# Attention scores in plain float32, each head on its own 64 rows of the array

## The chip, the cores and the metric

The kernel runs on one core of a Trainium2 chip. Its time is the device time of one execution in microseconds (us), as the median of several runs. TensorE (PE in the profile, its weight loads PEld) multiplies matrices out of SBUF into PSUM, VectorE (DVE) and ScalarE (ACT) do elementwise work, SP issues most of the DMA transfers. Each engine works through its own instructions in order, and semaphores order the engines among each other.

## The reference

Three stages follow each other, all in float32. The first is a retention (an attention with decay and without softmax) over 4 batches, 8 heads, 768 positions and a head size of 64:

```python
gamma = 1.0 - 2.0 ** (-5.0 - np.arange(H))
for t in range(S):
    state = gamma * state + outer(k[:, :, t], v[:, :, t])
    y[:, :, t] = q[:, :, t] @ state / sqrt(D)
```

Its output, 3072 tokens of 512, goes through `g(x @ w_in) @ w_out` (512 to 2048 to 512), where g(h) is 0 below -1, h above 1 and (h + 1)^2 / 4 between, and then through `((x @ w1) * (x @ w2)) @ w3 @ w_out2`, 512 to 1024 to 512.

## The kernel before

Tokens are cut into 6 tiles of 512, and a tile into 4 chunks of 128 positions, so that a batch is 6 chunks. The products with weights run in "split" form: each operand stands in SBUF as a high part (a cast to float32r) and a low part (what the cast left), and a product is three matmuls, high by high, high by low and low by high (`PASSES`). ScalarE makes the high part, VectorE subtracts it for the low part.

**Retention by chunks.** Within a chunk the sum over earlier positions is a product of scores: k times q for each head, masked to the causal triangle, times v with its decay (`v_dec`). What came before the chunk enters through a state of 64 by 64 for each head. A chunk has three stages, and each of the four engines has a function for each stage:

- "split": SP has loaded q transposed, k transposed, k and v. ScalarE casts q (each half of the 128 partitions, so each of the two heads of a pair, by itself, line 529) and k (line 532) into `q_parts` and `k_parts`. VectorE makes `v_dec` (line 662) and the low parts of q (line 668) and k (line 672), whose end releases `qk_split`. `q_parts` holds a pair of heads as [128 rows, 2 heads x 128 columns] with zeros in the other head's rows, so that one matmul over all 128 rows gives the scores of both heads side by side.
- "scores": TensorE waits for `qk_split` and runs 3 matmuls of 256 columns for each of the 4 pairs of heads, two pairs into each of two PSUM banks `attn_ps` (line 337). VectorE multiplies by the mask into `probs` (line 681).
- "out": TensorE waits for `probs` and adds, in plain float32, the state's part (line 354, 4 matmuls of 128 rows and 128 columns, not in a batch's first chunk), the new state (line 361, 8 matmuls, a head each, into one half of the partitions) and the scores times `v_dec` (line 365, 8 matmuls, likewise). It uses the same two banks. VectorE scales (line 696) and updates the state, ScalarE and VectorE split the result into `x_parts`.

**What it runs beside.** Layer 1 of tile T has 16 steps j. TensorE does "up" for step j (12 matmuls of 512 columns, line 386), "down" for step j - 2 (12 matmuls, line 404) and then the stages of tile T + 1's attention that stand at j in `ATTN_AT`: "split" at 0, 4, 8 and 11, "scores" at 2, 6, 10 and 13, "out" at 4, 8, 11 and 15. The first tile's attention has no layer 1 beside it: it runs between the 16 halves of the "fold", the product w3 @ w_out2 that is made once (line 421), in places given by `ATTN_AFTER_HALF`. The fold runs while the weights arrive in pieces through 4 staging buffers. SP loads a piece once VectorE has split the piece four before it (line 257), and the loads of the first chunks stand between the pieces in SP's order (`CHUNK_IN_ROW`). Layer 2 follows layer 1 of all tiles, without attention.

`k_raw`, the transposed k as it was loaded, lies in `attn_work` and is single, so SP waits for the split of the chunk before it loads the next (line 272). q, k and v have two buffers, by the chunk's parity.

Of the kernel before, what the change touches and what calls it, by code (L numbers as in the profile page):

```python
# [6 lines left out]
F32 = mybir.dt.float32  # L7
F32R = mybir.dt.float32r
ACT = mybir.ActivationFunctionType

P = 128
BATCH, HEADS, SEQ, HD = 4, 8, 768, 64
# [3 lines left out]
CHUNK = 128  # L16
# [4 lines left out]
PAIRS = HEADS // 2  # L21
KD = D // P
J1, J2 = FF1 // P, FF2 // P
HI, LO = 0, 1

PASSES = [(HI, HI), (HI, LO), (LO, HI)]
# [59 lines left out]
def retention_two_layers(nc, q_t, k_t, k, v, w_in, w_out, w1, w2, w3_t, w_out2, consts_d, out):  # L86
# [3 lines left out]
    with ctx:  # L90
        def sb(name, shape, dt=F32):
            return ctx.enter_context(nc.sbuf_tensor(name, shape, dt))

        def sem(name):
            return ctx.enter_context(nc.semaphore(name))
# [12 lines left out]
        qkv = sb("qkv", [P, 2, 3, D])  # L108


        q_parts = sb("q_parts", [P, 2, PAIRS, 2, CHUNK], F32R)
        k_parts = sb("k_parts", [P, 2, PAIRS, CHUNK], F32R)
        attn_work = sb("attn_work", [P, 2 * KD * TILE])
        consts = sb("consts", [P, HEADS + CHUNK + PAIRS + PAIRS * CHUNK])
        vdecay = consts[:, 0:HEADS]
        causal = consts[:, HEADS:HEADS + CHUNK]
# [4 lines left out]


        state = attn_work[:, 0:512].rearrange("p (a e) -> p a e", a=PAIRS)
        k_raw = attn_work[:, 512:1024].rearrange("p (a s) -> p a s", a=PAIRS)
        v_dec = attn_work[:, 1024:1536]
        probs = attn_work[:, 1536:2560].rearrange("p (a h s) -> p a h s", a=PAIRS, h=2)
        y_sb = attn_work[:, 2560:3072].rearrange("p (a s) -> p a s", a=PAIRS)
# [13 lines left out]
        def bank(name):  # L141
            return ctx.enter_context(nc.psum_tensor(name, [P, 512], F32))
        h_ps = [bank(f"h_ps{n}") for n in range(2)]
        attn_ps = [bank(f"attn_ps{n}") for n in range(2)]
# [4 lines left out]
        qkv_loaded = [sem(f"qkv_loaded{n}") for n in range(2)]  # L149
# [5 lines left out]
        zeroed = sem("zeroed")  # L155
        w_hi = sem("w_hi")
        w_split = sem("w_split")
        qk_hi = sem("qk_hi")
        qk_split = sem("qk_split")
        scores_done = sem("scores_done")  # L160
        probs_ready = sem("probs_ready")
        attn_done = sem("attn_done")
# [75 lines left out]
        def chunk_no(T, c):  # L238
            return CHUNKS * T + c
# [8 lines left out]
        def _(sp):  # L248
# [10 lines left out]
            def load_chunk(n):  # L259
                parity = n % 2  # L260
                batch, place = n // CPB, n % CPB * CHUNK
                rows = slice(place, place + CHUNK)
                if n >= 2:
                    sp.wait_ge(attn_done, n - 1)
                for m, src in ((1, k), (2, v)):
                    sp.dma_start(qkv[:, parity, m, :], src[batch].rearrange("s h d -> s (h d)")[rows, :]  # L266
                                 ).then_inc(qkv_loaded[parity], 16)
                for src, dst in ((q_t, qkv[:, parity, 0, :].rearrange("p (a s) -> p a s", a=PAIRS)),
                                 (k_t, k_raw)):
                    if src is k_t and n > 0:  # L270
                        sp.wait_ge(qk_split, n)
                    sp.dma_start(dst, src[batch].rearrange("(a h) d s -> (h d) a s", h=2)[:, :, rows]  # L272
                                 ).then_inc(qkv_loaded[parity], 16)

# [17 lines left out]
            for n in range(NSTAGE + EXTRA, len(FIRST_PIECES)):  # L292
                load_piece(n)
            load_chunk(0)
            for row in range(J2):
                for n in ROW_PIECES[row]:
                    load_piece(n)
                if row == min(CHUNK_IN_ROW):
                    sp.wait_ge(w_split, NSTAGE + 3)
                if row in CHUNK_IN_ROW:  # L300
                    load_chunk(CHUNK_IN_ROW[row])

            for j in range(J1):
                for n in FIRST_TILE_PIECES[j]:
                    load_piece(n)
                if j in CHUNK_IN_FIRST_TILE:
                    load_chunk(CHUNK_IN_FIRST_TILE[j])
# [22 lines left out]
        def _(pe):  # L330
            def attn_scores(T, c):


                pe.wait_ge(qk_split, chunk_no(T, c) + 1)
                for a in range(PAIRS):
                    for k_part, q_part in PASSES:
                        last = nc.tensor.matmul(attn_ps[a // 2][:, a % 2 * 2 * P:(a % 2 + 1) * 2 * P],  # L337
                                                k_parts[:, k_part, a, :],
                                                q_parts[:, q_part, a, :, :].rearrange("p h s -> p (h s)"),
                                                start=((k_part, q_part) == PASSES[0]),  # L340
                                                stop=((k_part, q_part) == PASSES[-1]))
                last.then_inc(scores_done, 1)

            def attn_out(T, c):
# [24 lines left out]
                last.then_inc(attn_done, 1)  # L369

            attn_stage = {"split": lambda T, c: None, "scores": attn_scores, "out": attn_out}

            def up(T, j):
# [132 lines left out]
        def _(act):  # L506
# [10 lines left out]

                nc.scalar.copy(piece_slot(n)[:, HI, :], raw).then_inc(w_hi, 1)

            def attn_split(T, c):  # L520

                n = chunk_no(T, c)
                parity = n % 2
                act.wait_ge(qkv_loaded[parity], 64 * (n // 2 + 1))
                if n > 0:
                    act.wait_ge(scores_done, n)
                for h in range(2):
                    rows = slice(HD * h, HD * h + HD)
                    nc.scalar.copy(q_parts[rows, HI, :, h, :],
                                   qkv[rows, parity, 0, :].rearrange("p (a s) -> p a s", a=PAIRS)  # L530
                                   ).then_inc(qk_hi, 1)
                nc.scalar.copy(k_parts[:, HI, :, :], k_raw).then_inc(qk_hi, 1)

            def attn_out(T, c):

                act.wait_ge(y_scaled, chunk_no(T, c) + 1)
                nc.scalar.copy(x_parts[:, T % 2, HI, :, c * CHUNK:(c + 1) * CHUNK], y_sb[:, :, :]).then_inc(x_hi, 1)

            attn_stage = {"split": attn_split, "scores": lambda T, c: None, "out": attn_out}

            def gate_step(T, j):

# [105 lines left out]
        def _(dve):  # L648
# [5 lines left out]
            def attn_split(T, c):  # L654

                n = chunk_no(T, c)
                parity = n % 2
                if n == 0:
                    dve.wait_ge(consts_loaded, 16)
                dve.wait_ge(qkv_loaded[parity], 64 * (n // 2 + 1))  # L660

                nc.vector.tensor_tensor(v_dec.rearrange("p (h d) -> p h d", h=HEADS),
                                        qkv[:, parity, 2, :].rearrange("p (h d) -> p h d", h=HEADS),
                                        vdecay.unsqueeze(2).to_broadcast([P, HEADS, HD]), ALU.mult)
                for h in range(2):
                    rows = slice(HD * h, HD * h + HD)
                    dve.wait_ge(qk_hi, 3 * n + h + 1)
                    nc.vector.tensor_tensor(q_parts[rows, LO, :, h, :],  # L668
                                            qkv[rows, parity, 0, :].rearrange("p (a s) -> p a s", a=PAIRS),
                                            q_parts[rows, HI, :, h, :].bitcast(F32), ALU.subtract)  # L670
                dve.wait_ge(qk_hi, 3 * n + 3)
                nc.vector.tensor_tensor(k_parts[:, LO, :, :], k_raw, k_parts[:, HI, :, :].bitcast(F32),  # L672
                                        ALU.subtract).then_inc(qk_split, 1)

            def attn_scores(T, c):

                dve.wait_ge(scores_done, chunk_no(T, c) + 1)
                if c == 0 and T >= 2:
                    dve.wait_ge(x1_stored, 16 * (T - 1))
                for b in range(2):  # L680
                    last = nc.vector.tensor_tensor(probs[:, 2 * b:2 * b + 2, :, :].rearrange("p a h s -> p (a h) s"),
                                                   attn_ps[b][:, :].rearrange("p (a s) -> p a s", a=4),
                                                   causal.unsqueeze(1).to_broadcast([P, 4, CHUNK]), ALU.mult)
                last.then_inc(probs_ready, 1)

            def attn_out(T, c):
# [25 lines left out]
                if 0 < in_batch < CPB - 1:  # L712
                    dve.wait_ge(state_added, (CPB - 1) * batch_no + in_batch + 1)
                    nc.vector.tensor_tensor(state, state, decay.to_broadcast([P, PAIRS, P]), ALU.mult)

            attn_stage = {"split": attn_split, "scores": attn_scores, "out": attn_out}

            def gate_step(T, j):
# [44 lines left out]
                empty_x1(T, attention)  # L763

            nc.vector.memset(half[:, :], 0.5)
            for h in range(2):
                nc.vector.memset(q_parts[HD * h:HD * h + HD, :, :, 1 - h, :].bitcast(F32), 0.0)
            nc.vector.memset(state, 0.0).then_inc(zeroed, 1)
            dve.wait_ge(zeroed, 1)

# [76 lines left out]
```

## Time and profile before

| | us |
|---|---|
| median of 3 runs (1069.21 to 1070.55) | 1070.19 |
| the profiled execution | 1069.93 |
| its span in the trace | 1068.1 |
| TensorE matmuls busy | 1054.3 |
| TensorE weight loads busy | 877.9 |
| VectorE busy | 494.8 |
| ScalarE busy | 313.6 |

The rows come from one profiled execution. Busy time of an engine is the union of its instructions. Matmuls overlap each other, so that a group of matmuls is best timed by the chain of waits, in which each piece ends where the next begins. In a group of instructions, "x" is their number, then come busy time and the mean length of one. A wait names what released it.

### The profile page before, as it was taken

Reading aid. Unit: us, or ns where it says so; the run is one execution under the profiler, and the core shown is the slowest. Engines: PE = TensorE matmul, PEld = TensorE weight load, DVE = VectorE, ACT = ScalarE, POOL = GpSimd, SP = SyncE. Lnnn points to the kernel's source line nnn. Section 1 sums busy time; section 2 is a strip of 40 time slices with the busy share of each in tenths; the row PEclk is TensorE's granted clock in tenths of the full one; section 3 lists DMA queues with packets and bytes.
Section 4 is the critical chain, followed back from the end, with each engine's and each line's share of the span. In section 5 each row is a group of like instructions: output and inputs, shape, how many; then the busy total and the mean of one; then the engine's idle time right before and its main releaser. Section 6 shows DMA issues by size and latency. Waiting matters only on the chain.

```text
span 1068.1 us, 12767 instructions
## 1 busy us (share of the span) xinstructions
PE 1054.3 (99%) x5376; PEld 877.9 (82%) x5376; DVE 494.8 (46%) x764; ACT 313.6 (29%) x521; POOL 0.2 (0%) x4
## 2 busy tenths in 40 slices
PE   6999999999999999999999999999999999999998
PEld 5788888888888888888888888888888888888886
DVE  6658765655555565655574656222222222212212
ACT  5435433322322232323232444212112221112111
POOL 0000000000000000000000000000000000000000
PEclk9999999999999999999999999999999999999999
DMA  8654422111211121211120340202002020010101
GB/s 264 205 184 127 136 84 79 40 40 41 79 40 40 40 79 41 61 48 51 40 80 1 109 138 29 79 1 79 1 1 79 1 79 1 20 60 1 40 0 40
DMA packets 73354, 68.28 MB, mean 64 GB/s; under 512 B 3536, under 2 KB 52688, under 8 KB 73296
## 3 DMA queue, kind: packets, MB, share of 16 engines
q1 hardware_dynamic: 68976, 59.07, 17.8%
q10 hardware_dynamic: 4320, 8.39, 2.1%
q8 instruction: 42, 0.69, 0.3%
q14 instruction: 16, 0.13, 0.0%
HBM read 52.76 MB, written 14.68 MB: 63 GB/s over the span
## 4 chain that ended last, share of the span: by engine, by line
PE 95%; DMA 2%; DVE 2%; SPq 1%; issue 0%; ACT 0%; DVEq 0%
PE h_ps L386 25%; PE acc_ps L404 25%; PE acc_ps L486 12%; PE h_ps L463 12%; PE attn_ps L463 12%; PE attn_ps L337 3%; PE attn_ps L365 2%; PE attn_ps L354 2%; PE h_ps L421 1%; DMA stage<-in_w_in 1%; PE attn_ps L361 1%; DMA attn_work<-in_k_t 1%; SPq L257 1%; DVE q_parts L668 0%; SPq L266 0%; SPq L272 0%
## 5 line engine op out<-in xcount | busy, mean ns | idle before, releaser
L386 PE MATMUL h_ps<-x_parts,slots_a 128*128 128x512 f32 x1152 | 277.4, 391 | 0.0
L404 PE MATMUL acc_ps<-g_parts,slots_b 128*128 128x512 f32 x1152 | 276.3, 390 | 0.0
L404 PEld LDWEIGHTS acc_ps<-g_parts,slots_b 128*128 128x128 f32 x1152 | 215.9, 188 | 45.5 <-issue 0.9
L386 PEld LDWEIGHTS h_ps<-x_parts,slots_a 128*128 128x128 f32 x1152 | 213.8, 188 | 45.7 <-issue 2.6
L793 DVE TENSOR_TENSOR gate<-gate,attn_ps 128x512 f32<-128x512 f32 x48 | 33.0, 687 | 256.5 <-PE attn_ps L463 256.5
L463 PE MATMUL h_ps<-x_parts,slots_a 128*128 128x512 f32 x576 | 138.4, 389 | 0.0
L463 PE MATMUL attn_ps<-x_parts,slots_a 128*128 128x512 f32 x576 | 138.4, 389 | 0.0
L486 PE MATMUL acc_ps<-slots_b,g_parts 128*128 128x512 f32 x576 | 137.4, 389 | 0.0
L486 PEld LDWEIGHTS acc_ps<-slots_b,g_parts 128*128 128x128 f32 x576 | 108.1, 188 | 22.4
L463 PEld LDWEIGHTS h_ps<-x_parts,slots_a 128*128 128x128 f32 x576 | 108.1, 188 | 22.4
L463 PEld LDWEIGHTS attn_ps<-x_parts,slots_a 128*128 128x128 f32 x576 | 108.1, 188 | 22.4
L553 ACT CAST g_parts<-gate 128x512 fp32r<-128x512 f32 x96 | 59.5, 620 | 204.8 <-PE acc_ps L404 129.1
L729 DVE TENSOR_TENSOR g_parts<-gate,g_parts 128x512 fp32r<-128x512 f32 x96 | 66.5, 692 | 102.9 <-ACT g_parts L553 102.9
L724 DVE SCALAR_TENSOR_TENSOR gate<-gate 128x512 f32<-128x512 f32 x96 | 66.2, 690 | 101.1 <-ACT gate L548 101.1
L548 ACT ACTIVATE gate<-h_ps,half 128x512 f32<-128x512 f32 x96 | 66.0, 688 | 127.2 <-PE h_ps L386 127.1
L626 ACT COPY gate<-h_ps 128x512 f32<-128x512 f32 x48 | 28.2, 587 | 159.3 <-PE h_ps L463 159.3
L630 ACT CAST g_parts<-gate 128x512 fp32r<-128x512 f32 x48 | 29.8, 620 | 140.4 <-DVE gate L793 140.4
L727 DVE TENSOR_TENSOR gate<-gate,h_ps 128x512 f32<-128x512 f32 x96 | 65.9, 687 | 3.3
L421 PE MATMUL h_ps<-slots_b 128*128 128x512 f32 x192 | 49.2, 412 | 6.3 <-DVE slots_b L651 6.3
L421 PEld LDWEIGHTS h_ps<-slots_b 128*128 128x128 f32 x192 | 37.5, 200 | 15.4 <-DVE slots_b L651 7.0
L795 DVE TENSOR_TENSOR g_parts<-gate,g_parts 128x512 fp32r<-128x512 f32 x48 | 33.2, 692 | 32.9 <-ACT g_parts L630 32.9
L337 PEld LDWEIGHTS attn_ps<-q_parts,k_parts 128*128 128x128 f32 x288 | 37.4, 191 | 6.6 <-DVE k_parts L672 5.1
(48 smaller groups left out, 541.7 us busy)
## 6 DMA issues: line engine op xcount, KB each, us to landing
qkv<-in_k SPq DMA_DIRECT2D x24, 256.0 KB, 2.7
qkv<-in_v SPq DMA_DIRECT2D x24, 256.0 KB, 3.0
qkv<-in_q_t SPq DMA_DIRECT2D x24, 256.0 KB, 3.7
attn_work<-in_k_t SPq DMA_DIRECT2D x24, 256.0 KB, 2.9
x_scratch<-attn_work ACTq DMA_DIRECT2D x6, 1024.0 KB, 4.4
attn_work<-x_scratch SPq DMA_DIRECT2D x6, 1024.0 KB, 5.6
stage<-in_w_out SPq DMA_DIRECT2D x19, 256.0 KB, 3.5
stage<-in_w_in SPq DMA_DIRECT2D x16, 256.0 KB, 4.2
```

The lines of the kernel that those rows point to most:

```text
L337: last = nc.tensor.matmul(attn_ps[a // 2][:, a % 2 * 2 * P:(a % 2 + 1) * 2 * P], k_parts[:, k_part, a, :], q_parts[:, q_part, a, :, :].rea ...
L386: last = nc.tensor.matmul(h_ps[j % 2][:, 0:TILE], slots_a[:, j, w, kc * P:(kc + 1) * P], x_parts[:, T % 2, x, kc, :], start=(kc == 0 and ( ...
L404: last = nc.tensor.matmul(acc_ps[m][:, 0:TILE], slots_b[:, j, w, m * P:(m + 1) * P], g_parts[:, j % 2, x, :], start=(j == 0 and (w, x) == ...
L421: last = nc.tensor.matmul(h_ps[row % 2][:, :], w3_slot(row, jc // 4)[:, w, jc % 4 * P:(jc % 4 + 1) * P], out2_slot(jc)[:, x, :], start=(jc ...
L463: last = nc.tensor.matmul(bank_[:, 0:TILE], weights[:, w, kc * P:(kc + 1) * P], x_parts[:, T % 2, x, kc, :], start=(kc == 0 and (w, x) == ...
L486: last = nc.tensor.matmul(acc_ps[m][:, :], g_parts[:, j % 2, x, m * P:(m + 1) * P], slots_b[:, j, w, :], start=(j == 0 and (x, w) == PASSE ...
L548: nc.scalar.activation(gate[:, j % 2, :], h_ps[j % 2][:, 0:TILE], ACT.Relu, bias=half[:, 0:1], scale=0.5).then_inc(relu_done, 1)
L553: nc.scalar.copy(g_parts[:, j % 2, HI, :], gate[:, j % 2, :]).then_inc(g_hi, 1)
L724: nc.vector.scalar_tensor_tensor(out=r, in0=r, scalar=1.0, in1=r, op0=ALU.min, op1=ALU.mult).then_inc(squared, 1)
L727: nc.vector.tensor_tensor(r, r, h_ps[j % 2][:, 0:TILE], ALU.max).then_inc(g_done, 1)
L729: nc.vector.tensor_tensor(g_parts[:, j % 2, LO, :], r, g_parts[:, j % 2, HI, :].bitcast(F32), ALU.subtract).then_inc(g_split, 1)
L795: nc.vector.tensor_tensor(g_parts[:, j % 2, LO, :], p, g_parts[:, j % 2, HI, :].bitcast(F32), ALU.subtract).then_inc(p_split, 1)
```

## The change

The scores are computed by plain float32 matmuls out of the loaded q and k, without parts. A head's matmul reads its own 64 partitions of k and q and writes 128 columns of its own bank: the first head of each pair goes to bank 0 and the second to bank 1. `q_parts`, `k_parts`, ScalarE's casts and VectorE's subtractions for them, and the two clears of `q_parts` at the start go. `k_raw` becomes a tile of its own with two buffers, and SP's wait before its load goes. The scores wait for `v_decayed`, which the multiplication for `v_dec` releases. ScalarE has no "split" stage left. The mask reads a bank for each head in place of a bank for each two pairs.

```diff
@@ -108,8 +108,7 @@
         qkv = sb("qkv", [P, 2, 3, D])
 
 
-        q_parts = sb("q_parts", [P, 2, PAIRS, 2, CHUNK], F32R)
-        k_parts = sb("k_parts", [P, 2, PAIRS, CHUNK], F32R)
+        k_raw = sb("k_raw", [P, 2, PAIRS, CHUNK])
         attn_work = sb("attn_work", [P, 2 * KD * TILE])
         consts = sb("consts", [P, HEADS + CHUNK + PAIRS + PAIRS * CHUNK])
         vdecay = consts[:, 0:HEADS]
@@ -121,7 +120,6 @@
 
 
         state = attn_work[:, 0:512].rearrange("p (a e) -> p a e", a=PAIRS)
-        k_raw = attn_work[:, 512:1024].rearrange("p (a s) -> p a s", a=PAIRS)
         v_dec = attn_work[:, 1024:1536]
         probs = attn_work[:, 1536:2560].rearrange("p (a h s) -> p a h s", a=PAIRS, h=2)
         y_sb = attn_work[:, 2560:3072].rearrange("p (a s) -> p a s", a=PAIRS)
@@ -155,8 +153,7 @@
         zeroed = sem("zeroed")
         w_hi = sem("w_hi")
         w_split = sem("w_split")
-        qk_hi = sem("qk_hi")
-        qk_split = sem("qk_split")
+        v_decayed = sem("v_decayed")
         scores_done = sem("scores_done")
         probs_ready = sem("probs_ready")
         attn_done = sem("attn_done")
@@ -266,9 +263,7 @@
                     sp.dma_start(qkv[:, parity, m, :], src[batch].rearrange("s h d -> s (h d)")[rows, :]
                                  ).then_inc(qkv_loaded[parity], 16)
                 for src, dst in ((q_t, qkv[:, parity, 0, :].rearrange("p (a s) -> p a s", a=PAIRS)),
-                                 (k_t, k_raw)):
-                    if src is k_t and n > 0:
-                        sp.wait_ge(qk_split, n)
+                                 (k_t, k_raw[:, parity, :, :])):
                     sp.dma_start(dst, src[batch].rearrange("(a h) d s -> (h d) a s", h=2)[:, :, rows]
                                  ).then_inc(qkv_loaded[parity], 16)
 
@@ -331,14 +326,15 @@
             def attn_scores(T, c):
 
 
-                pe.wait_ge(qk_split, chunk_no(T, c) + 1)
+                n = chunk_no(T, c)
+                parity = n % 2
+                pe.wait_ge(v_decayed, n + 1)
                 for a in range(PAIRS):
-                    for k_part, q_part in PASSES:
-                        last = nc.tensor.matmul(attn_ps[a // 2][:, a % 2 * 2 * P:(a % 2 + 1) * 2 * P],
-                                                k_parts[:, k_part, a, :],
-                                                q_parts[:, q_part, a, :, :].rearrange("p h s -> p (h s)"),
-                                                start=((k_part, q_part) == PASSES[0]),
-                                                stop=((k_part, q_part) == PASSES[-1]))
+                    for h in range(2):
+                        rows = slice(HD * h, HD * h + HD)
+                        last = nc.tensor.matmul(attn_ps[h][:, a * P:(a + 1) * P], k_raw[rows, parity, a, :],
+                                                qkv[rows, parity, 0, a * P:(a + 1) * P],
+                                                start=(a == 0), stop=True, skip_group_check=True)
                 last.then_inc(scores_done, 1)
 
             def attn_out(T, c):
@@ -517,26 +513,12 @@
 
                 nc.scalar.copy(piece_slot(n)[:, HI, :], raw).then_inc(w_hi, 1)
 
-            def attn_split(T, c):
-
-                n = chunk_no(T, c)
-                parity = n % 2
-                act.wait_ge(qkv_loaded[parity], 64 * (n // 2 + 1))
-                if n > 0:
-                    act.wait_ge(scores_done, n)
-                for h in range(2):
-                    rows = slice(HD * h, HD * h + HD)
-                    nc.scalar.copy(q_parts[rows, HI, :, h, :],
-                                   qkv[rows, parity, 0, :].rearrange("p (a s) -> p a s", a=PAIRS)
-                                   ).then_inc(qk_hi, 1)
-                nc.scalar.copy(k_parts[:, HI, :, :], k_raw).then_inc(qk_hi, 1)
-
             def attn_out(T, c):
 
                 act.wait_ge(y_scaled, chunk_no(T, c) + 1)
                 nc.scalar.copy(x_parts[:, T % 2, HI, :, c * CHUNK:(c + 1) * CHUNK], y_sb[:, :, :]).then_inc(x_hi, 1)
 
-            attn_stage = {"split": attn_split, "scores": lambda T, c: None, "out": attn_out}
+            attn_stage = {"split": lambda T, c: None, "scores": lambda T, c: None, "out": attn_out}
 
             def gate_step(T, j):
 
@@ -661,26 +643,17 @@
 
                 nc.vector.tensor_tensor(v_dec.rearrange("p (h d) -> p h d", h=HEADS),
                                         qkv[:, parity, 2, :].rearrange("p (h d) -> p h d", h=HEADS),
-                                        vdecay.unsqueeze(2).to_broadcast([P, HEADS, HD]), ALU.mult)
-                for h in range(2):
-                    rows = slice(HD * h, HD * h + HD)
-                    dve.wait_ge(qk_hi, 3 * n + h + 1)
-                    nc.vector.tensor_tensor(q_parts[rows, LO, :, h, :],
-                                            qkv[rows, parity, 0, :].rearrange("p (a s) -> p a s", a=PAIRS),
-                                            q_parts[rows, HI, :, h, :].bitcast(F32), ALU.subtract)
-                dve.wait_ge(qk_hi, 3 * n + 3)
-                nc.vector.tensor_tensor(k_parts[:, LO, :, :], k_raw, k_parts[:, HI, :, :].bitcast(F32),
-                                        ALU.subtract).then_inc(qk_split, 1)
+                                        vdecay.unsqueeze(2).to_broadcast([P, HEADS, HD]), ALU.mult).then_inc(v_decayed, 1)
 
             def attn_scores(T, c):
 
                 dve.wait_ge(scores_done, chunk_no(T, c) + 1)
                 if c == 0 and T >= 2:
                     dve.wait_ge(x1_stored, 16 * (T - 1))
-                for b in range(2):
-                    last = nc.vector.tensor_tensor(probs[:, 2 * b:2 * b + 2, :, :].rearrange("p a h s -> p (a h) s"),
-                                                   attn_ps[b][:, :].rearrange("p (a s) -> p a s", a=4),
-                                                   causal.unsqueeze(1).to_broadcast([P, 4, CHUNK]), ALU.mult)
+                for h in range(2):
+                    last = nc.vector.tensor_tensor(probs[:, :, h, :],
+                                                   attn_ps[h][:, :].rearrange("p (a s) -> p a s", a=PAIRS),
+                                                   causal.unsqueeze(1).to_broadcast([P, PAIRS, CHUNK]), ALU.mult)
                 last.then_inc(probs_ready, 1)
 
             def attn_out(T, c):
@@ -763,8 +736,6 @@
                 empty_x1(T, attention)
 
             nc.vector.memset(half[:, :], 0.5)
-            for h in range(2):
-                nc.vector.memset(q_parts[HD * h:HD * h + HD, :, :, 1 - h, :].bitcast(F32), 0.0)
             nc.vector.memset(state, 0.0).then_inc(zeroed, 1)
             dve.wait_ge(zeroed, 1)
```

## Rows read from the trace of the kernel before

**Rows 1.** The page's first part: busy us, share of the span, instructions.

```profile
...
PE 1054.3 (99%) x5376; PEld 877.9 (82%) x5376; DVE 494.8 (46%) x764; ACT 313.6 (29%) x521; POOL 0.2 (0%) x4
...
```

**Rows 2.** Waits of TensorE: line waited for, us in total, times, longest us.

```profile
...
PE h_ps L421 <- DVE slots_b L651: 6.3, 2, 5.8
PE attn_ps L337 <- DVE k_parts L672: 3.5, 2, 2.1
```

**Rows 3.** One stretch: busy us of PE, PEld, DVE, ACT, POOL; clock; DMA.

```profile
...
51.30:672.00 620.70, 620.70 (x3419) 520.43 (x3420) 373.66 (x581) 211.16 (x349) 0.00 (x0) 1.00 0.22 70
...
```

**Rows 4.** The chain of waits, 178 to 192 us: start us, us, what.

```profile
...
186.21 1.43 PE attn_ps L337 x12
187.64 2.75 PE h_ps L386 x12
...
```

**Rows 5.** The chain of waits, 196 to 212 us.

```profile
...
198.55 0.89 PE attn_ps L354 x8
199.44 0.61 PE attn_ps L361 x16
200.05 0.88 PE attn_ps L365 x16
200.93 2.95 PE h_ps L386 x12
...
206.60 2.72 PE h_ps L386 x12
...
```

**Rows 6.** Groups of TensorE instructions by line and shape: count, busy us, mean ns.

```profile
...
L365 PE MATMUL attn_ps<-attn_work 128*64 128x128 f32 x384 | 25.3, 274 | 0.0
...
L354 PE MATMUL attn_ps<-qkv,attn_work 128*128 128x128 f32 x160 | 21.0, 274 | 0.0
L354 PEld LDWEIGHTS attn_ps<-qkv,attn_work 128*128 128x128 f32 x160 | 20.9, 191 | 1.6
L365 PEld LDWEIGHTS attn_ps<-attn_work 128*64 128x64 f32 x384 | 20.6, 137 | 0.5
...
```

**Rows 7.** Groups by line and shape, VectorE's split and mask.

```profile
...
L668 DVE TENSOR_TENSOR q_parts<-qkv,q_parts 64x512 fp32r<-64x512 f32 x48 | 32.8, 683 | 0.3
L681 DVE TENSOR_TENSOR attn_work<-attn_ps,consts 128x512 f32<-128x512 f32 x48 | 30.8, 684 | 1.7 <-PE attn_ps L337 1.2
...
L672 DVE TENSOR_TENSOR k_parts<-attn_work,k_parts 128x512 fp32r<-128x512 f32 x24 | 16.6, 693 | 0.3
...
```

**Rows 8.** Timeline, 0 to 45 us: start us, us, instructions, idle before, releaser.

```profile
...
4.32 1.29 DVE L651 TENSOR_TENSOR slots_b<-stage,slots_b 128x512 fp32r<-128x512 f32 x2 [0.57 <-ACT slots_b L518]
...
17.50 0.69 DVE L662 TENSOR_TENSOR attn_work<-qkv,consts 128x512 f32<-128x512 f32 x1 [1.92 <-DMA attn_work<-in_k_t]
...
20.25 1.69 PE L337 MATMUL attn_ps<-q_parts,k_parts 128*128 128x256 f32 x12 [2.09 <-DVE k_parts L672]
...
35.94 1.69 PE L337 MATMUL attn_ps<-q_parts,k_parts 128*128 128x256 f32 x12 [1.37 <-DVE k_parts L672]
...
```

**Rows 9.** The chain of waits, 0 to 75 us.

```profile
...
18.20 0.59 DVE q_parts L668
...
33.88 0.59 DVE q_parts L668
...
35.89 0.61 DVE slots_b L651
...
39.02 5.51 DMA stage<-in_w_in
...
48.59 0.60 DVE attn_work L662
...
51.25 1.70 PE attn_ps L337 x12
...
```

**Rows 10.** Waits of SP's queue.

```profile
...
SPq L266 <- PE attn_ps L365: 290.1, 20, 20.6
...
SPq L272 <- DVE k_parts L672: 122.6, 20, 13.2
...
```

## The prediction

> **What bounds the kernel now.** I read the busy shares first. TensorE's matmul row is busy for 1054.3 us of a span of 1068.1 us, VectorE for 46% and ScalarE for 29% [rows 1]. A busy matmul row can hide slack, since matmuls overlap, so I read next for what TensorE waits: in the whole span it waits for others for 9.8 us, 6.3 us of it at the first fold matmuls and 3.5 us at the scores' matmul, line 337, for the split of k [rows 2]. Both are over before the scores of the third chunk begin: from 51.30 us to 672.00 us, the end of layer 1, the matmul row is busy for 620.70 us of 620.70 us at a granted clock of 1.00, VectorE for 373.66 us [rows 3]; behind that layer no attention is left. So the end moves by two things only: by how much sooner or later the third chunk's scores start, and by how long TensorE takes for the scores of the 22 chunks from there on. Work that goes from ScalarE or VectorE after 51 us is worth nothing by itself.
>
> The place of the change in steady state is one group of matmuls between a "down" and an "up" step. In the chain such a group of line 337, 12 matmuls, takes 1.43 us, 119 ns each, and the "up" step behind it takes 2.75 us where one behind a "down" step takes 2.72 us [rows 4, 5]. The scores of a chunk so cost 1.43 + 0.03 = 1.46 us of the path.
>
> **What replaces it.** Per chunk 12 matmuls of 256 columns on all 128 rows become 8 matmuls of 128 columns in plain float32, four for each half of the rows. The trace has plain float32 already, in the attention's second stage: line 354 runs 4 matmuls in a chunk and the chain shows 8 there, line 365 runs 8 and the chain shows 16 [rows 5]. Each plain float32 matmul is thus two pairs of weight load and matmul, and the new scores are 16 pairs a chunk where there were 12.
>
> What a pair costs is the open question, and two rows bound it. Line 354 uses the whole array: 0.89 us for 8 pairs, 111 ns a pair. Line 365 also has 128 columns, but its two heads go to two halves of the array's columns: 0.88 us for 16 pairs, 55 ns a pair [rows 5]. One of its matmuls still takes 274 ns, as line 354's does [rows 6], so the pitch has halved because two halves run at once. No row shows two halves of the array's rows at work. If they run at once too, 16 pairs cost 0.88 us; if not, 16 x 0.111 = 1.78 us. I take 0.88 us: the new loop has line 365's order (pair, then head), each head stands on its own half in the same way, and the two heads write to different banks.
>
> Going in and out of a divided array is not free. Line 361, the first divided group, has 16 pairs of 64 columns; at half of line 365's columns these should take 0.44 us, and they take 0.61 us [rows 5]: 0.17 us for the entry. Its weight loads have 64 columns (137 ns, as line 365's); the scores' have 128 (191 ns in line 354, 54 ns more) [rows 6], and the first of them is not hidden, so I take 0.17 + 0.06 = 0.23 us, rounded up. The exit is in the "up" step behind line 365: 2.95 us against 2.72 us, 0.23 us [rows 5]. Today's scores pay neither beyond the 0.03 us. The bounds of both together are 0.03 us, if splitting the rows needs no such pause, and 0.46 us, if it costs as much as splitting the columns, which I take since that is the nearest row.
>
> The Trainium skill has the pause as a rule, in "TensorEngine Tiling (Array Packing)", Key Properties: a change of tiling mode, not just of tile, drains TensorE. It says so of row tiling as well, for which no row here stands; with it the scores cost 0.88 + 0.46 us, without it 0.88 + 0.03 us.
>
> Together: 0.88 + 0.46 = 1.34 us against 1.46 us, 0.12 us a chunk, and 22 x 0.12 = 2.6 us.
>
> **The work taken from ScalarE and VectorE.** A chunk loses three casts on ScalarE and, behind them, three subtractions on VectorE (two of 683 ns, one of 693 ns, 2.06 us) [rows 7]. After 51 us TensorE hides all of it. Before, it is on the path. For the first chunk TensorE sits idle for 2.09 us until the k subtraction is done; the decay of v, the new release, which by the diff waits for nothing but the loads, ends at 17.50 + 0.69 = 18.19 us, and the idle time began at 20.25 - 2.09 = 18.16 us [rows 8]. So 2.0 us of this wait go. For the second chunk it is idle for 1.37 us before 35.94 us [rows 8]; there the decay of v ends at 33.88 us, and 2.0 us of subtractions follow it [rows 9].
>
> What is late next? TensorE comes to the second scores at 35.94 - 1.37 - 2.0 - 0.1 = 32.4 us. The decay of v would be ready at 33.88 us if nothing upstream moved, so up to 1.5 us of idle time could stay; the subtractions of the first chunk, in the chain from 18.20 us on [rows 9], also go from the path to the next weights' splits, which can pull this in by up to 2 us. The DMA queue limits that, since the weights wait for their own transfers. For the third chunk TensorE now starts at 51.25 us, with hardly a wait, at the end of the k subtraction; the decay of v there ends at 48.59 + 0.60 = 49.19 us [rows 9]. Behind the second chunk's subtractions stands the split of the weight at 35.89 us, and behind that SP's load and the transfer at 39.02 us that the chain follows [rows 9]; these start up to 2.0 us sooner. The decay of v for the third chunk then ends at 47.2 us or before. TensorE by its own work could be there at 51.25 - 2.09 - 1.37 - 2 x 0.12 = 47.5 us. The ends are 49.2 us (nothing upstream moves) and 47.5 us (everything does), a gain of 2.0 to 3.7 us; I take 3.2 us, as the way through the second chunk's subtractions is in the chain itself.
>
> **The rest costs nothing that I can find.** The mask's two multiplies (684 ns) [rows 7] only change which bank each reads and keep their 512 elements. k's transposed chunk gets two buffers, so SP no longer waits for the split: it waited 122.6 us there and 290.1 us at line 266 for the second stage's end [rows 10]; the first wait goes, the second takes over, and nothing on TensorE waited for either. Four DMAs a chunk stay, with the same sizes. The score matmuls wait for the decay of v, behind VectorE's earlier steps, but that is issued two steps ahead of the scores (stage 0 against 2) and earlier than the k subtraction that it replaces. If this cover were gone, a chunk would pay at most the 0.68 us of that one multiply. Two start-up clears of q's parts also go; VectorE's first weight split, at 4.32 us, waited for ScalarE and not for them [rows 8], so I count nothing.
>
> **The sum.** 3.2 us at the start and 2.6 us over 22 chunks are 5.8 us. The profiled execution took 1069.93 us (span 1068.1 us and 1.8 us around it), 0.3 us under the median of 1070.19 us, so the sum gives 1064.1 us, and by the median 1064.4 us; I say 1064.2 us.
>
> **The rivals.**
>
> 1. Row halves run at once and the switch is free (or nearly): 0.88 + 0.03 = 0.91 us, 0.55 us saved a chunk, 22 x 0.55 = 12.1 us and 3.7 us at the start: 1054 us. For it: today's scores show only 0.03 us at the exit when the shape changes. Against it: both ends of the column-split stage show a pause.
>
> 2. Slower, one mechanism: the two heads' pairs do not overlap, because each 128-column weight load into a half of the rows takes its turn. Then 16 pairs take 1.78 us, with the pauses 2.24 us, 0.78 us more a chunk: 22 x 0.78 = 17.2 us less 1.6 us at the start (3.2 us less two chunks' extra 0.8 us): about 1085.5 us. It decides from a pitch of some 64 ns a pair on ((1.46 - 0.46) / 16 = 0.0625 us), if the pauses are as I take them. For it: a load of 128 columns takes 54 ns longer than one of 64 [rows 6], so line 365's overlap was seen with loads of half the columns. Against it: line 361 has 16 loads of 64 columns in 0.61 us, entry included [rows 5]; at 54 ns each in turn they would need 0.86 us, so loads of two column halves do overlap.
>
> The Trainium skill speaks to this in "TensorE: Matmul & The Clock Gate", LDWEIGHTS: a load's time goes by its columns, and fewer rows don't shorten it. By that each head's load costs as much as a full one, which is this rival if they take turns; the trace agrees on the columns (191 against 137 ns) and shows nothing on the rows.
>
> 3. Milder form of the same: the array is not divided at all for 64 rows, the 16 pairs go one after the other without pauses: 1.78 + 0.03 = 1.81 us, 0.35 us more a chunk, 7.7 us, less 2.5 us at the start: 1075 us. For it: line 354's 111 ns pitch; against it as above.
>
> 4. The pauses are longer than for columns, some 0.1 us each way: the gain of 2.6 us becomes a loss of 1.8 us, with the start's 3.2 us a time near 1068.7 us, no change that can be told.
>
> **How the numbers follow.** My forecast has a chance of 0.60, with its own range 1061 to 1067 us (start 2.0 to 3.7 us, pauses 0.3 to 0.5 us). Rival 1 has 0.13, rival 2 0.12, rival 3 0.08, rival 4 0.07. The range of 8 in 10 reaches from rival 1 to rival 3, 1054 to 1076 us, and leaves out rival 2. About 0.2% (2.1 us) is what a measurement can tell from no change: faster is the forecast and rival 1 and a little of rival 4, 0.74; within it, most of rival 4, 0.06; slower, rivals 2 and 3, 0.20.
>
> **What would show it.** In the chain the scores' group of 16 should read some 1.1 us (0.88 us and the entry), and the "up" step behind it 2.95 us instead of 2.75 us. A group near 1.8 us or above means no overlap; an "up" step at 2.75 us means no pause. TensorE's wait at the scores should fall from 3.5 us to under 1.5 us and the third chunk's scores should start near 48 us instead of 51.25 us. From there the chain must be TensorE alone again; if another engine stands in it, the prediction is wrong in what bounds the kernel.

## The result

The changed kernel took 1063.05 us (median of 4 runs, 1062.75 to 1063.15) against 1069.94 us before (4 runs): a ratio of 0.9934, with a 95% interval of 0.9921 to 0.9948. That is 6.9 us faster, where 5.8 us were forecast. The profiled execution took 1063.07 us, its span is 1061.2 us.

The page's first part of the changed kernel stands in the first block, the waits of TensorE (line waited for, us in total, times, longest us) in the second:

```profile
PE 1049.7 (99%) x5472; PEld 864.7 (81%) x5472; DVE 446.6 (42%) x690; ACT 273.9 (26%) x449; POOL 0.2 (0%) x4
```

```profile
PE h_ps L417 <- DVE slots_b L633: 6.3, 2, 5.9
PE attn_ps L335 <- DVE attn_work L644: 1.9, 2, 1.4
```

Against [rows 1, 2]: VectorE lost 48 us of work and ScalarE 40 us, but the end moved by 6.9 us, since TensorE stays busy for 99%. The wait at the scores fell from 3.5 to 1.9 us; 6.3 us at the first fold matmuls stayed. The place of the change in steady state, in the chain of waits (start us, us, what):

```profile
179.49 2.72 PE acc_ps L400 x12
182.21 1.09 PE attn_ps L335 x16
183.30 2.95 PE h_ps L382 x12
```

Here 16 pairs take 1.09 us where 12 took 1.43 us, and the "up" step behind them rose from 2.75 to 2.95 us [rows 4]. So a chunk's scores cost 1.09 + 0.23 = 1.32 us instead of 1.46 us. The groups by line and shape say how the 16 pairs fit into 1.09 us:

```profile
L335 PE MATMUL attn_ps<-qkv,k_raw 64*128 64x128 f32 x384 | 27.9, 285 | 1.9 <-DVE attn_work L644 1.9
...
L335 PEld LDWEIGHTS attn_ps<-qkv,k_raw 64*128 64x128 f32 x384 | 23.3, 187 | 10.5 <-issue 7.7 <-DVE attn_work L644 2.8
```

A load on 64 rows takes 187 ns, about as long as one on 128 rows (191 ns), and a matmul 285 ns on average [rows 6]. Neither got cheaper by having half the rows. 8 pairs of line 354 took 0.89 us, and 16 of these take 0.88 us plus the entry: two are under way at once.

The start, in the chain and in the timeline (there with the idle time before, and its releaser):

```profile
3.67 5.97 DMA qkv<-in_w_t
...
13.69 6.18 DMA stage<-in_w_t
...
23.15 6.26 DMA stage<-in_w_in
...
30.08 0.69 DVE slots_a L633
30.77 0.60 DVE attn_work L669
...
32.17 0.69 DVE x_parts L683
32.87 0.61 DVE attn_work L644
33.52 1.16 PE attn_ps L335 x16
34.68 5.67 PE h_ps L417 x24
...
48.40 1.09 PE attn_ps L335 x16
```

```profile
18.11 1.16 PE L335 MATMUL attn_ps<-qkv,k_raw 64*128 64x128 f32 x16 [0.49 <-DVE attn_work L644]
...
33.52 1.16 PE L335 MATMUL attn_ps<-qkv,k_raw 64*128 64x128 f32 x16 [1.42 <-DVE attn_work L644]
```

The first chunk's scores wait 0.49 us instead of 2.09 us, the second's still 1.42 us [rows 8]. From 33.52 us on the chain is TensorE alone until the last matmul; the third chunk's scores start at 48.40 us instead of 51.25 us [rows 9].

These are the waits of one execution, and they shift from one execution of the kernel to the next. The same kernel was profiled twice more, in e5 and in e8. In e5 TensorE does not wait at the scores at all, in e8 it waits longer than here. The first line is the third chunk's scores in e5, the other two are the wait and the third chunk's scores in e8:

```profile
48.44 1.09 PE attn_ps L335 x16
```

```profile
PE attn_ps L335 <- DVE attn_work L644: 2.9, 2, 1.7
```

```profile
49.41 1.09 PE attn_ps L335 x16
```

The times follow the third chunk's start: 1063.07 us here, 1063.03 us in e5 and 1064.05 us in e8. So the wait at the scores by itself is no measure of the gain, and the start's share of it is known to about 1 us.

**Where the 6.9 us are.** 2.85 us lie before the third chunk's scores. The 22 chunks from there on give 22 x 0.14 = 3.1 us. The third chunk's group had been 1.70 us instead of 1.43 us before, because it started just behind a wait, like the first two groups, which took 1.69 us [rows 8, 9]: 0.3 us. That makes 6.2 us, and the chain confirms it: layer 2 begins at 666.26 us instead of 672.50 us, as these two lines of the kernel after and the kernel before show.

```profile
666.26 1.81 PE h_ps L459 x8
```

```profile
672.50 1.59 PE h_ps L463 x7
```

The other 0.6 us of the span come after the last matmul: SP's wait for the last stores took 1.8 us instead of 2.4 us in these two executions. Nothing in the change touches it.

### The profile page after: what moved, and what is told of

It is laid out like the page before. It is cut to its first block, busy times and chain, and to the rows that moved or that the text cites. A ratio compares the mean times of both kernels' runs of the same rounds, so it can differ in the third digit from the quotient of the medians.

```text
span 1061.2 us, 12790 instructions
## 1 busy us (share of the span) xinstructions
PE 1049.7 (99%) x5472; PEld 864.7 (81%) x5472; DVE 446.6 (42%) x690; ACT 273.9 (26%) x449; POOL 0.2 (0%) x4
## 4 chain that ended last, share of the span: by engine, by line
PE 97%; DMA 2%; DVE 1%; SPq 0%; ACT 0%; issue 0%
PE h_ps L382 25%; PE acc_ps L400 25%; PE acc_ps L482 12%; PE attn_ps L459 12%; PE h_ps L459 12%; PE h_ps L417 2%; PE attn_ps L335 2%; PE attn_ps L361 2%; PE attn_ps L350 2%; PE attn_ps L357 1%; DMA stage<-in_w_in 1%; DMA stage<-in_w_t 1%; DMA qkv<-in_w_t 1%; DVE slots_b L633 0%; SPq L254 0%; ACT slots_b L514 0%
## 5 line engine op out<-in xcount | busy, mean ns | idle before, releaser
L382 PEld LDWEIGHTS h_ps<-x_parts,slots_a 128*128 128x128 f32 x1152 | 213.5, 188 | 48.3 <-issue 2.6
L633 DVE TENSOR_TENSOR slots_b<-stage,slots_b 128x512 fp32r<-128x512 f32 x41 | 27.7, 686 | 11.5 <-ACT slots_b L514 11.3
```

The costliest lines, as they stand in the source:

```text
L382: last = nc.tensor.matmul(h_ps[j % 2][:, 0:TILE], slots_a[:, j, w, kc * P:(kc + 1) * P], x_parts[:, T % 2, x, kc, :], start=(kc == 0 and ( ...
```

## The experiments

e1, e2 and e4 were executed once each. Their times are far from the changed kernel's, and what a chunk costs in them is read from the chain.

**The score loop turned (e1).**

```diff
-                for a in range(PAIRS):
-                    for h in range(2):
+                for h in range(2):
+                    for a in range(PAIRS):
```

> The changed kernel with its score loop turned: all four pairs of the first head's half, then all four of the second's, so that neighbouring matmuls stand on the same 64 rows. Theory (two row halves run at once only when neighbours stand on different halves): 16 pairs at 111 ns, the whole-array pitch of plain float32, about 1.75 to 1.80 us instead of 0.88, so the chain's score group reads about 2.0 us instead of 1.09 us and the time is near 1063 + 22 x 0.88 = 1082 us. Rival (a matmul over 64 rows is cheaper by itself, whatever its neighbour): 1.09 us and 1063 us as before.

Measured: 1080.06 us, 17 us above the changed kernel. The chain shows the group, and the busy view of line 335 cut into four stretches of about a third of a microsecond (PE busy and its matmuls in that stretch, then the loads, the granted clock, the DMA share and GB/s; one that reaches into two stretches counts in both) shows inside it:

```profile
190.25 1.64 PE attn_ps L335 x16
191.89 2.96 PE h_ps L382 x12
```

```profile
190.38:190.72 0.34, 0.34 (x4) 0.34 (x4) 1.00 0.00 0
190.72:191.05 0.33, 0.33 (x7) 0.33 (x7) 1.00 0.00 0
191.05:191.38 0.33, 0.33 (x8) 0.33 (x5) 1.00 0.00 0
191.38:191.72 0.34, 0.34 (x5) 0.31 (x3) 1.00 0.00 0
```

The same 384 pairs in another order cost 0.55 us more a chunk. So the rival is out: 64 rows alone do not make a pair cheap, its neighbour does. The turned loop changes two things about the neighbour, since each head has its own half and its own bank. In line 361 of the changed kernel (365 before) two column halves write to one bank, and its 16 pairs take 0.88 us, so that for columns no change of bank is needed; for rows no run parts the bank from the half. The size was off: 1.64 - 0.21 = 1.43 us are 13 pitches of 111 ns, not 16. The counts are higher in the middle of the group than at its ends, as if the second head's first matmuls ran beside the first head's last ones; which record belongs to which head the trace does not say. 22 x 0.55 us are 12 us; the other 5 us are nearly all in the start, where the third chunk's scores begin at 53.11 us (more of that below, under e6).

**Every score twice (e2).**

```diff
-                for a in range(PAIRS):
+                for a in [*range(PAIRS), *range(PAIRS)]:
```

> The changed kernel with every score matmul issued a second time in the same group, 32 pairs a chunk. Theory (55 ns a pair, and 0.44 us a chunk for going in and out of the divided array, paid once for a group): 0.88 us more a chunk, the group at 1.97 us, the up step behind it still 2.95 us, the time near 1063 + 22 x 0.88 + 1 = 1083 us. Rival (no pause, a pair costs 1.32 / 16 = 82 ns): 1.32 us more a chunk, near 1093 us.

Measured: 1084.68 us. In the chain:

```profile
216.15 1.99 PE attn_ps L335 x32
218.14 2.95 PE h_ps L382 x12
```

The second 16 pairs add 0.90 us, 56 ns each, and the "up" step does not change. What is left of the first 1.09 us, 0.2 us, is paid once for a group: the entry. With the exit's 0.23 us (2.95 against 2.72 us) dividing the array costs 0.43 us a chunk. The rival of 82 ns a pair is out.

**The old work and the old release, the new matmuls (e3).** ScalarE's three casts and VectorE's three subtractions are back, with tiles of their own that no matmul reads.

```diff
+            def attn_split(T, c):
+                ...
+                nc.scalar.copy(k_parts[:, HI, :, :], k_raw[:, parity, :, :]).then_inc(qk_hi, 1)
-                pe.wait_ge(v_decayed, n + 1)
+                pe.wait_ge(qk_split, n + 1)
```

> The changed kernel with the casts and subtractions of q and k put back (into tiles that nobody reads) and the scores released by the last subtraction, as before the change. The matmuls are those of the changed kernel. Theory (the work taken from ScalarE and VectorE counts only before 51 us, where it delayed the first scores): the third chunk's scores start near 51 us instead of 48.4 us, TensorE's waits there come back to about 3.5 us, and the time is 2.5 to 3.0 us above the changed kernel, about 1066 us. Rival A (the start-up gain came from TensorE's shorter scores): no more than 0.5 us above, 1063.5 us. Rival B (the relief also counts in the layer-1 tiles): more than 4 us above, over 1067 us.

Measured: 1065.76 us (5 runs, 1064.74 to 1066.67; ratio to before 0.9962, 0.9947 to 0.9976). TensorE's wait at the scores and the third chunk's scores in the chain:

```profile
PE attn_ps L338 <- DVE k_parts L670: 3.6, 1, 3.6
```

```profile
51.45 1.09 PE attn_ps L338 x16
```

So 2.7 us of the gain go with the release and the work, and the rest stays with the new matmuls. Both rivals miss: 1065.76 us is neither 1063.5 us nor over 1067 us. In the profiled execution the wait stood whole at the first chunk, not in two parts, and TensorE's clock fell during it, of which I had not thought (see e6).

**The whole array (e4).** Plain float32 without a divided array.

```diff
+                    last = nc.tensor.matmul(attn_ps[a // 2][:, a % 2 * 2 * P:(a % 2 + 1) * 2 * P],
+                                            k_raw[:, parity, a, :],
+                                            q_wide[:, a, :, :].rearrange("p h s -> p (h s)"),
+                                            start=True, stop=True)
```

> Plain float32 scores without dividing the array: ScalarE copies q into a tile with zeros in the other head's rows, and 4 matmuls of 128 rows and 256 columns a chunk give both heads, 8 pairs of load and matmul. Theory (a plain float32 pair's pitch goes by its columns, 111 ns at 128, so some 220 ns at 256; no pause without division): 1.76 us, the up step behind it 2.75 us, 0.47 us a chunk more than the changed kernel, about 1063 + 22 x 0.47 + 0 to 1 = 1073 to 1075 us, slower than before the change. Rival (the 111 ns is the weight load's, so 256 columns cost about 120 ns): 0.96 us and no pause, 0.33 us a chunk less than the changed kernel, about 1056 us.

Measured: 1072.81 us. In the chain:

```profile
211.36 1.73 PE attn_ps L336 x8
213.08 2.73 PE h_ps L384 x12
```

A pair with 256 columns takes 216 ns, about twice the 111 ns at 128, so the moving columns set the pitch. The "up" step behind it takes 2.73 us: plain float32 alone brings no pause, the divided array does. Plain float32 alone, at 1.73 + 0.01 us, is slower than the three passes in float32r at 1.46 us; only the divided array brings it to 1.32 us, pauses included.

**Release and work apart (e5 to e7).** e5 is the changed kernel again, as the base. e6 is e3 with the scores released by `v_decayed`. e7 is the changed kernel with another release:

```diff
-                pe.wait_ge(v_decayed, n + 1)
+                pe.wait_ge(qkv_loaded[parity], 64 * (n // 2 + 1))
+                if n > 0:
+                    pe.wait_ge(y_scaled, n)
+                    pe.wait_ge(state_added, (CPB - 1) * (n // CPB) + min(n % CPB, CPB - 1))
```

> The changed kernel once more, beside e6 and e7 on the same chip, as their base. All theories: about 1063 us, 6 to 7.5 us under the kernel before.

> The changed kernel with the casts and subtractions of q and k put back (read by nobody), but the scores still released by the decay of v. It parts the start-up gain: release, or work. Theory of the prediction (the first scores come sooner by the release, but where the subtractions stay in VectorE's order the splits and loads behind them don't move, and the third chunk's scores are held to about 49.2 us): 0.8 us above the changed kernel. Rival A (the release alone is the gain): within 0.3 us of it. Rival B (the work alone is the gain): 2.5 us or more above it, as with the old release.

> A version that may beat both: the scores no longer wait for the decay of v but for what they use, the loaded q and k and the two banks read out by VectorE (its scaling and its state update of the chunk before). Theory (the 0.49 us and 1.42 us that TensorE still waits before the first and second scores are all due to that release): both waits fall to a few tenths together, the third chunk's scores start near 46.8 us instead of 48.4 us, and the time is 1.3 to 1.8 us under the changed kernel, about 1061.5 us. Rival (the weights' transfers hold TensorE anyway): the wait moves to the fold's matmuls, and the time stays within 0.4 us of the changed kernel.

Measured: e5 1064.19 us (1062.70 to 1067.57), e6 1066.18 us (1065.95 to 1067.02), e7 1062.42 us (1061.05 to 1064.60). The spread of e5, 4.9 us, is twelve times that of the first four runs of the same kernel, and in this kernel it goes with the clock: the three executions with a mean granted clock of 1.000 took 1062.70, 1063.03 and 1063.09 us, the three with 0.997 to 0.998 took 1065.29 to 1067.57 us. In the kernel before it does not: 15 of its executions beside the experiments had 0.996 to 0.998 and took 1069.27 to 1071.57 us, 8 had 1.000 and took 1069.07 to 1071.20 us. None of e5's longer executions was profiled. The profiled execution of e7, at 0.998, shows a fall of the clock. First its chain, then the busy time of the engines (PE, PEld, DVE, ACT, POOL, then the granted clock, the DMA share and GB/s):

```profile
33.42 1.16 PE attn_ps L337 x16
34.58 7.28 PE h_ps L419 x24
```

```profile
15.00:34.80 19.80, 17.73 (x124) 14.05 (x123) 10.18 (x17) 7.51 (x14) 0.00 (x0) 1.00 0.85 242
34.90:38.20 3.30, 3.30 (x9) 2.60 (x8) 2.82 (x5) 0.62 (x1) 0.00 (x0) 0.50 0.73 230
38.30:60.00 21.70, 21.70 (x164) 18.01 (x163) 13.46 (x23) 7.89 (x14) 0.00 (x0) 1.00 0.78 239
```

The granted clock fell from 1.00 (2.4 GHz) to 0.50 (1.2 GHz) from about 34.8 to 38.3 us, shortly after TensorE had waited 1.78 us for the second scores. The theory of e7 was wrong about that wait: the first scores waited 0.3 us, for a load, but the second waited longer than in the changed kernel, now for VectorE's state update, and the third started at 49.92 us (48.3 us without the fall), not near 46.8 us.

```profile
PE attn_ps L337 <- DVE attn_work L678: 1.8, 1, 1.8
```

The 24 fold matmuls behind it took 7.28 us instead of 5.67 us, so the fall cost 1.6 us. e6 had its clock fall too, behind a wait of 2.66 us, and its mean clock is 0.997 or 0.998 in all five executions:

```profile
35.03 1.54 PE L339 MATMUL attn_ps<-qkv,k_raw 64*128 64x128 f32 x16 [2.66 <-DVE attn_work L661]
```

```profile
35.70:39.00 3.30, 3.30 (x16) 2.59 (x13) 3.25 (x6) 1.79 (x4) 0.00 (x0) 0.50 0.24 82
```

Its third chunk's scores start at 51.47 us, 3.07 us later than in the changed kernel's first profile. 1.51 us of that is the second scores' start (35.03 against 33.52 us), and 1.55 us is the slow clock (1.54 + 6.84 us in its chain for what took 1.16 + 5.67 us). The kept subtractions stand in its chain again, ahead of the split of the next weight and of the transfer that the second scores wait for:

```profile
19.64 0.69 DVE k_parts L671
20.33 0.60 DVE slots_a L650
...
24.19 6.73 DMA stage<-in_w_in
```

The changed kernel's chain has this transfer at 23.15 us. But the times do not decide between the three expectations. Against its base e5 the medians differ by 2.0 us, more than my 0.8 us and rival A's 0.3 us and less than rival B's 2.5 us. At the same mean clock they do not differ: e5's three executions at 0.997 to 0.998 have a median of 1066.12 us, e6's five 1066.18 us, and e6 has none at 1.000. So whether the early release alone would give the gain at a steady clock stays open; my 0.8 us left the clock out.

In e1 and e3 the clock fell as well, for longer: from 35.0 to 41.7 us in e1, from 19.4 to 26.0 us in e3. So e3's 2.7 us are not the bare wait in that execution. Its two executions at a mean clock of 1.000 were no faster, though: they took 1065.68 and 1066.67 us, where the changed kernel's ten at 1.000 took 1062.61 to 1064.05 us, so that release and work together count at the steady clock too. The fall accounts for 3.2 us of the 4.7 us that e1 loses before its third chunk: the second scores and the 24 fold matmuls behind them took 2.71 + 7.85 us in its chain, where the first scores took 1.71 us and such fold matmuls take 5.67 us at the full clock.

e7's own gain can be read only between executions at the same clock: its four at 1.000 took 1061.05 to 1063.49 us, e5's three 1062.70 to 1063.09 us. That is no clear difference.

**Removing the wait behind the fall (e8 to e10).** e8 is the changed kernel, a third base. A row is two halves of the fold. In e9 ScalarE and VectorE do the attention's stages of rows 2 and 4 (the "out" of one chunk and the "split" of the next) ahead of the row's first weight piece, on which the chain of the changed kernel stands from 23.15 to 30.77 us. e10 adds e7's release.

```diff
+                early = row in (2, 4)
+                if early:
+                    first_attention(2 * row)
                 for n in ROW_PIECES[row][:1]:
                     piece_lo(n)
-                first_attention(2 * row)
+                if not early:
+                    first_attention(2 * row)
```

> The changed kernel once more, as the base of e9 and e10 on their chip. All theories: 1062.7 to 1063.2 us where the granted clock stays at 1.00, 2 to 4 us more in an execution where it falls for some microseconds in the start.

> The changed kernel with one order turned on ScalarE and VectorE: in rows 2 and 4 of the fold the attention's stages come before the first weight piece of the row. Theory (the 1.42 us that TensorE waits before the second scores come from VectorE standing behind the transfer of that piece, and a longer wait there is what lets the clock fall in some executions): the wait goes, the third chunk's scores start near 47.0 us instead of 48.4 us, the time is 1061.6 us, and no execution has its clock fall in the start, so that the slowest stays under 1063 us. Rival A (the pieces now come late): TensorE waits in the fold, 1063 us or more. Rival B (the clock falls by chance, whatever TensorE waits for there): a median near 1061.6 us but executions 2 to 4 us above it as often as in e8.

> e9 together with the release of e7 (scores wait for the loads and the read-out banks, not for the decay of v). Theory: the second scores have no wait left to win, the first scores win 0.3 to 0.5 us, so 0.3 to 0.5 us under e9, about 1061.2 us. Rival: no difference from e9, within 0.2 us.

Measured: e8 1063.05 us (1062.61 to 1064.05), e9 1061.14 us (1060.91 to 1062.09), e10 1060.46 us (1060.11 to 1061.47), with ratios to before of 0.9936, 0.9921 and 0.9914 (e10: 0.9900 to 0.9927). Every execution of e9 is under every one of e8, and every execution of e9 and e10 had a clock of 1.00. The waits and the chain of e9:

```profile
PE attn_ps L335 <- DVE attn_work L648: 1.0, 1, 1.0
```

```profile
18.63 1.16 PE attn_ps L335 x16
...
32.63 1.09 PE attn_ps L335 x16
...
47.44 1.09 PE attn_ps L335 x16
```

The second scores no longer wait, the 1.0 us is the first scores', and the third start at 47.44 us: the wait did come from VectorE's place behind the transfer. The wait alone would not show it, since e5's profile has none there either, but no profile of the changed kernel has the third scores before 48.40 us, and the times do not overlap. Rival A is out. On rival B the runs say less: e8's five executions had a mean clock of 0.999 or above too, so that e9's steady clock shows only that nothing fell, not that the turned order prevents it. e10 is 0.7 us under e9 by the medians, in the direction expected, but the two ranges overlap. e10 is the fastest kernel here, 9.1 us under the kernel before.

## Why the prediction was right

- **What bounds the kernel.** Right. From the third chunk's scores on TensorE is the chain, and 88 us less work on the other engines bought nothing there: e3, which puts that work back for all 24 chunks, loses only 2.7 us, and in its profiled execution the third chunk's scores alone start 3.05 us later.
- **The pitch of a pair.** Right: 56 ns (e2) where 55 ns were taken from line 365's row. The rival with pairs in turn, 1085.5 us, would have needed 1.78 us in a group.
- **The pauses.** Taken as 0.23 us each way from the column-split stage; measured 0.2 us in (e2) and 0.23 us out. Row halves pay what column halves pay; the rivals with free switching, with an undivided array and with longer pauses are out. The gain of a chunk is 0.14 us, not 0.12 us: over 22 chunks 3.1 us where the sum had 2.6 us. The Trainium skill states in "TensorEngine Tiling (Array Packing)", Key Properties, that a change of tiling mode drains TensorE, and gives no price; the 0.43 us that a group on row halves pays here agree with it.
- **The start.** Nearly right: 2.85 us instead of 3.2 us. TensorE came to the second scores at 32.10 us (32.4 us forecast) and waited 1.42 us (up to 1.5 us forecast); the third scores were to start near 48 us and started at 48.40 us. The way through the transfer moved less than I took: the second chunk's decay of v ended at 33.48 us instead of 33.88 us [rows 9], 0.4 us of the up to 2 us that I allowed, since the transfer ahead of it started 0.9 us sooner than in the kernel before but took 0.5 us longer, as the first line below shows beside 23.15 and 6.26 us above. The first scores still waited 0.49 us, where I had counted nothing, but they were released as forecast: the decay of v ended at 18.05 us (18.19 us forecast), and TensorE came 0.54 us sooner, because its first 33 fold matmuls took 9.70 us instead of 10.22 us (third and second line below). The change does not alter those, and the changed kernel too took 10.53 us for them in e5. The waits together are 1.9 us, not under 1.5 us; e5 and e8, with none and 2.9 us, show that this sign was no good one.

```profile
24.06 5.76 DMA stage<-in_w_in
```

```profile
7.93 10.22 PE L421 MATMUL h_ps<-slots_b 128*128 128x512 f32 x33 [0.55 <-DVE slots_b L651]
```

```profile
7.92 9.70 PE L417 MATMUL h_ps<-slots_b 128*128 128x512 f32 x33 [0.45 <-DVE slots_b L633]
```

- **What the sum left out.** I counted the third chunk's old group at 1.43 us, and it was 1.70 us [rows 9]; that is 0.3 us. The last stores' shorter wait is another 0.6 us of this one execution. With the chunks' 0.5 us more and the start's 0.35 us less these account for the 1.1 us between the forecast and the result.
- **The clock.** Not in the prediction at all. It said nothing of a fall of the granted clock in the start. The executions of e5 with a mean clock below 0.999 took 2.3 to 4.5 us more than the others. The four runs of the result had 0.999 or 1.000; that none of them fell below was luck, as far as the prediction goes.

## What to carry to other kernels

A narrow matmul is worth dividing the array for only if its neighbours alternate between the halves (here each with its own bank) and the group is long enough to pay the pauses: here 0.43 us a group, so that 16 pairs gained 0.14 us of 1.46 us, and without the alternation they lost. To price a form that a trace does not hold, take the nearest divided group in it and keep pitch, entry and exit apart. Work taken from an engine that is not the bound counts only in the stretch where the bound waits for it; look there for what is late next, and for the clock behind each wait.

## What was not expected of the hardware

TensorE's granted clock can fall to half at a wait in the start: it did so behind 1.78 us in e7, 1.95 us in e1 and 2.66 us in e6, and during 3.63 us in e3. It did not fall in the profiled execution of the kernel before, at a wait of 2.09 us [rows 8], nor in those of the changed kernel, at 1.42 us and, in e8, 1.72 us, so the length of the wait alone does not decide it. A fall cost 1.6 us in e7. It need not show in the time, as the executions of the kernel before and of e3 say. What sets it off in one execution and not in the next stays open; the runs show only that the mean clock of one and the same kernel, e5, was lower in some executions.
